# Regrouping layer 4's output blocks between the products of layer 3: 4, 4, 4 becomes 3, 9

### Which function is being tuned?

```python
x = windowed_attention(q, k, v)                 # 4 x 8 heads, 576 positions, window 64
x = x.transpose(0, 2, 1, 3).reshape(2304, 512)
h = max(x @ w1, x @ w2, x @ w3)                 # layer 1: 512 -> 768
y = h @ w_out                                   # layer 2: 768 -> 512
h = y @ w_in                                    # layer 3: 512 -> 2048
g = where(h >= 1, h, where(h <= -1, 0, (h + 1) ** 2 / 4))
out = g @ w_out2                                # layer 4: 2048 -> 512
```

### What does the change do?

A period's twelve blocks stand in two groups, three behind product 0 and nine behind product 2, where there were three groups of four behind products 0, 2 and 4. Products 3 to 6 and the next period's product 0 follow each other directly. The making of g's output 1 moves from the end of its period to the start of the next (`larger`, `g_high`, `g_low`), its clamp of output 2 stays in the period, and `g` gets a third buffer, for which the staging area moves up. Part 3 of y's split (and part 4 on ScalarE) moves to the next period, with the others. Layer 4's weight split 3 moves from period 3 to period 2.

```diff
-BETWEEN = (4, 0, 4, 0, 4, 0, 0)
+BETWEEN = (3, 0, 9, 0, 0, 0, 0)
+
+G_AT = (0, 1, 0, 2)
...
-    g, at = place("g", [P, 2, MTOK], F32, at)
+    g, at = place("g", [P, 3, MTOK], F32, at)
...
# ScalarE
-            hi(gT[:, k, 0, :], g[:, k % 2, :]).then_inc(g_hi, 1)
+            hi(gT[:, k, 0, :], g[:, G_AT[k], :]).then_inc(g_hi, 1)
-        W4_IN = {1: 2, 3: 3, 10: 4, 11: 5, 12: 6, 13: 7}
+        W4_IN = {1: 2, 2: 3, 10: 4, 11: 5, 12: 6, 13: 7}
             if g_at > 0:
-                square(g_at - 1, 2)
+                g_high(g_at - 1, 1)
                 square(g_at - 1, 3)
...
             if g_at - 1 in Y_IN:
-                y_part(Y_IN[g_at - 1], 5)
-                y_part(Y_IN[g_at - 1], 6)
+                for m in (3, 4, 5, 6):
+                    y_part(Y_IN[g_at - 1], m)
...
+            if g_at in W3_IN:
+                for part in range(3):
+                    w3_parts(W3_IN[g_at], part)
             if ends is not None:
-                block_out(ends, 0)
-                block_out(ends, 1)
+                for b in range(4):
+                    block_out(ends, b)
             if g_at > 0:
                 copy(g_at, 2)
-            if g_at in W3_IN:
-                w3_parts(W3_IN[g_at], 0)
-                w3_parts(W3_IN[g_at], 1)
             square(g_at, 1)
-            g_high(g_at, 1)
-            if g_at in W3_IN:
-                w3_parts(W3_IN[g_at], 2)
-            if g_at in Y_IN:
-                y_part(Y_IN[g_at], 3)
-                y_part(Y_IN[g_at], 4)
+            if g_at == PERIODS - 1:
+                g_high(g_at, 1)
+            square(g_at, 2)
             if ends is not None:
-                for b in range(2, 5):
-                    block_out(ends, b)
+                block_out(ends, 4)
...
# VectorE
-            after(dve, g_lo, 4 * g_at + k - 1)
-            dve.tensor_tensor(g[:, k % 2, :], output(g_at, k), g_sq[:, k % 2, :], ALU.max).then_inc(g_done, 1)
+            after(dve, g_lo, 4 * g_at + (-1, -2, 1, 0)[k])
+            dve.tensor_tensor(g[:, G_AT[k], :], output(g_at, k), g_sq[:, k % 2, :], ALU.max).then_inc(g_done, 1)
             if g_at > 0:
+                larger(g_at - 1, 1)
                 clamp(g_at - 1, 3)
                 larger(g_at - 1, 2)
                 larger(g_at - 1, 3)
...
             add(g_at, 1)
             if g_at == 0:
                 add(g_at, 2)
             clamp(g_at, 1)
-            if g_at == 0:
-                clamp(g_at, 2)
-            larger(g_at, 1)
...
+            if g_at == PERIODS - 1:
+                larger(g_at, 1)
             if g_at > 0:
                 add(g_at, 2)
-                clamp(g_at, 2)
+            clamp(g_at, 2)
...
# GpSimd
             if g_at > 0:
+                g_low(g_at - 1, 1)
                 g_low(g_at - 1, 2)
                 g_low(g_at - 1, 3)
...
             if g_at - 1 in Y_IN:
-                for m in (4, 5, 6):
+                for m in (3, 4, 5, 6):
                     y_part(Y_IN[g_at - 1], m)
...
-            g_low(g_at, 1)
...
-            if g_at in Y_IN:
-                y_part(Y_IN[g_at], 3)
+        g_low(PERIODS - 1, 1)
```

More of the change, by code:

```diff
@@ L267, in attention_mlp_kernel @@
     h1s, H1S_END = place("h1s", [P, 2, 2, C1, MTOK], F32R, at)
-    stage, at = place("stage", [P, 3 * 2 * DM], F32, H1S_END)
+    RAW_AT = H1S_END + 4 * MTOK // 3
+    stage, at = place("stage", [P, 3 * 2 * DM], F32, RAW_AT)
     half, at = place("half", [P, 8], F32, max(at, A_END))
@@ L285, in attention_mlp_kernel @@
     g_sq, at = place("g_sq", [P, 2, MTOK], F32, at)
-    g, at = place("g", [P, 2, MTOK], F32, at)
-    assert at <= H1S_END
-    raw3, at = place("raw3", [P, 2, DM], F32, H1S_END)
+    g, at = place("g", [P, 3, MTOK], F32, at)
+    assert at <= RAW_AT
+    raw3, at = place("raw3", [P, 2, DM], F32, RAW_AT)
     raw4, at = place("raw4", [P, 2, DM], F32, at)
     s_sums, at = place("s_sums", [P, 4, 2 * P], F32, at)
-    assert at == H1S_END + 4 * 3 * 2 * DM
-    part_in, _ = place("part_in", [P, 2 * QB, DM], F32, H1S_END)
+    assert at == RAW_AT + 4 * 3 * 2 * DM
+    part_in, _ = place("part_in", [P, 2 * QB, DM], F32, RAW_AT)
     gT, at = place("gT", [P, 4, 2, MTOK], F32R, H_AT + KC * N * 4)
@@ L810, in _ @@
                 y_part(Y_IN[g_at], 2)
+            if g_at in W3_IN:
+                for part in range(3):
+                    w3_parts(W3_IN[g_at], part)
             if ends is not None:
-                block_out(ends, 0)
-                block_out(ends, 1)
+                for b in range(4):
+                    block_out(ends, b)
             if g_at > 0:
                 copy(g_at, 2)
-            if g_at in W3_IN:
-                w3_parts(W3_IN[g_at], 0)
-                w3_parts(W3_IN[g_at], 1)
             square(g_at, 1)
-            g_high(g_at, 1)
-            if g_at in W3_IN:
-                w3_parts(W3_IN[g_at], 2)
-            if g_at in Y_IN:
-                y_part(Y_IN[g_at], 3)
-                y_part(Y_IN[g_at], 4)
+            if g_at == PERIODS - 1:
+                g_high(g_at, 1)
+            square(g_at, 2)
             if ends is not None:
-                for b in range(2, 5):
-                    block_out(ends, b)
-        square(PERIODS - 1, 2)
+                block_out(ends, 4)
         square(PERIODS - 1, 3)
@@ L1001, in _ @@
             clamp(g_at, 1)
-            if g_at == 0:
-                clamp(g_at, 2)
-            larger(g_at, 1)
-            if ends is not None:
-                block_out(ends, 2)
-                block_out(ends, 3)
+            if g_at == PERIODS - 1:
+                larger(g_at, 1)
             if g_at > 0:
                 add(g_at, 2)
-                clamp(g_at, 2)
+            clamp(g_at, 2)
         clamp(PERIODS - 1, 3)
@@ L1083, in g_low @@
             pool.wait_ge(g_hi, 4 * g_at + k + 1)
-            lo(gT[:, k, 1, :], g[:, k % 2, :], gT[:, k, 0, :]).then_inc(g_lo, 1)
+            lo(gT[:, k, 1, :], g[:, G_AT[k], :], gT[:, k, 0, :]).then_inc(g_lo, 1)
         for j in range(2):
```

### What does the profiler show before the change?

How to read it: one execution, slowest core, us unless ns; L and a number is a source line. 1 busy time by engine, 2 the same in 40 slices (tenths; PEclk the granted TensorE clock), 3 DMA queues, 4 the chain that set the end, 5 groups by cost and what they waited for, 6 DMA issues and landing times.

```text
span 748.9 us, 12712 instructions
## 1 busy us (share of the span) xinstructions
PE 740.1 (99%) x4731; PEld 656.1 (88%) x4731; DVE 329.1 (44%) x744; ACT 331.7 (44%) x795; POOL 310.2 (41%) x239
## 2 busy tenths in 40 slices
PE   7999999999999999999999999999999999999997
PEld 6998888888888888999989898989989898898986
DVE  3642342143222023353156743656765473367334
ACT  6854453444420201454255553464554455345332
POOL 5741221112110520565066852675775275267221
PEclk9999999999999999999999999999999999999999
DMA  9752321121102100110011020011220004001302
GB/s 339 259 179 80 113 88 59 60 87 29 30 1 83 58 1 1 56 56 0 0 57 30 28 85 1 1 71 42 64 78 2 1 0 165 5 2 57 113 1 84
DMA packets 24040, 46.18 MB, mean 62 GB/s; under 512 B 2224, under 2 KB 3632, under 8 KB 23984
## 3 DMA queue, kind: packets, MB, share of 16 engines
q1 hardware_dynamic: 23552, 44.93, 17.6%
q10 hardware_dynamic: 432, 0.49, 0.2%
HBM read 37.55 MB, written 7.86 MB: 61 GB/s over the span
## 4 chain that ended last, share of the span: by engine, by line
PE 97%; DVE 1%; ACT 1%; DMA 0%; issue 0%; POOL 0%; SPq 0%; DVEq 0%; ACTq 0%
PE wide L537 30%; PE wide L616 26%; PE bank L596 24%; PE wide L569 10%; PE bank L523 3%; PE wide L499 2%; PE bank L508 2%; DMA q<-q_dram 0%; ACT prob L638 0%; DVE part_in L966 0%; PE wide L544 0%; DVE prob L851 0%; POOL prob L1028 0%; ACT safe L647 0%; ACT pT L653 0%
## 5 line engine op out<-in xcount | busy, mean ns | idle before, releaser
L537 PE MATMUL wide<-xT,w 128*128 128x512 f32 (+1 forms) x1080 | 234.7, 373 | 0.0
L537 PEld LDWEIGHTS wide<-xT,w 128*128 128x128 f32 x1080 | 186.4, 188 | 34.7 <-issue 2.1
L616 PE MATMUL wide<-w4s,gT 128*128 128x512 f32 x864 | 210.1, 392 | 0.0
L596 PE MATMUL bank<-yT,w3s 128*128 128x384 f32 x1008 | 188.2, 337 | 0.8 <-issue 0.8
L616 PEld LDWEIGHTS wide<-w4s,gT 128*128 128x128 f32 x864 | 161.2, 188 | 31.1
L596 PEld LDWEIGHTS bank<-yT,w3s 128*128 128x128 f32 x1008 | 178.2, 188 | 6.8 <-issue 1.1
L1020 POOL TENSOR_TENSOR gT<-g,gT 128x384 fp32r<-128x384 f32 x96 | 106.6, 1121 | 177.2 <-ACT gT L633 177.2
L759 ACT ACTIVATE g_sq<-g_sq,half 128x384 f32<-128x384 f32 x96 | 58.1, 615 | 125.5 <-DVE g_sq L953 125.1
L1028 POOL TENSOR_TENSOR prob<-prob,row_inv 128x512 f32<-128x512 f32 x36 | 38.1, 1063 | 152.7 <-DVE row_inv L857 152.6
L941 DVE TENSOR_TENSOR pu<-bank,pu 128x384 f32<-128x384 f32 x72 | 40.2, 558 | 137.5 <-PE bank L596 131.9
L871 DVE TENSOR_TENSOR h<-wide,h 128x512 f32<-128x512 f32 (+1 forms) x60 | 38.1, 635 | 95.0 <-PE wide L537 94.8
(11 more groups left out here) (54 smaller groups left out, 532.9 us busy)
## 6 DMA issues: line engine op xcount, KB each, us to landing
v<-v_dram SPq DMA_DIRECT2D x36, 256.0 KB, 4.2
raw<-w_dram SPq DMA_DIRECT2D x16, 512.0 KB, 3.6
h<-moe_w_dram SPq DMA_DIRECT2D x12, 384.0 KB, 6.1
k<-k_dram SPq DMA_DIRECT2D x16, 288.0 KB, 5.0
q<-q_dram SPq DMA_DIRECT2D x16, 256.0 KB, 4.2
part_dram<-o_sb SPq DMA_DIRECT2D x12, 256.0 KB, 2.2
part_in<-part_dram SPq DMA_DIRECT2D x2, 1536.0 KB, 7.2
out_dram<-part_in SPq DMA_DIRECT2D x11, 256.0 KB, 2.7
```

The costliest lines, as they stand in the source:

```text
L537: mm = pe.matmul(acc[gr % 2][:, 0:cols], w123[:, wp, w, kc, c * P:(c + 1) * P], xT[:, x_side(t), xp, kc, 0:cols], start=(kc == x == 0), st ...
L596: mm = pe.matmul(bank[:, 0:MTOK], w3s[j % HALF_F][:, wp, W_OF[m], kc * P:(kc + 1) * P], yT[:, m, yp, kc, :], start=(m in (0, 1, 3) and kc ...
L616: mm = pe.matmul(acc4[b], gT[:, k, gp, tb * P:(tb + 1) * P], w4s[pair_f(g) % HALF_F][:, wp, f, :], start=(first and x == 0), stop=(last an ...
```

### How long did it take before?

| | before |
|---|---|
| median of three runs | 751.05 us |
| profiled execution, its time | 750.74 us |
| profiled execution, its span | 748.9 us |
| TensorE (PE) busy | 740.1 us, 99% |
| VectorE / ScalarE / GpSimd busy | 44% / 44% / 41% |
| layer 3 products, L596 (1008 matmuls) | 188.2 us busy |
| layer 4 blocks, L616 (864 matmuls) | 210.1 us busy |
| share of TensorE in the chain that ended last | 97% |

### What did the forecast say?

The prediction took TensorE, busy 99% of the span, as the bound. From 751.05 us it took off 1.0 for switches and 0.8 for the wait and added 1.5 of new waits: 750.75, say 750.6 us, range 748.4 to 753.4 us.

### Faster or slower?

Change in run time: -0.31%.

The changed kernel took 748.21 us (median of eight runs, 747.90 to 750.27) against 750.99 us for the kernel before: ratio 0.9969, interval 0.996 to 0.9978. It is faster, by 0.22% to 0.40%. The forecast's bound of 0.3% lies inside that interval, and the median just past it.

What follows compares the result with a forecast made beforehand.

Steps and rivals of the forecast that it cites:

- bound of 0.3%: Whole kernel: limit between the forecast outcomes; faster by over 0.3% had chance 0.22, slower by over 0.3% had 0.26.
- The outcome held likeliest: Whole kernel: time within 0.3% of the kernel before, chance 0.52.
- 1.8 us of gains: Layers 3 and 4: 1.0 us from fewer group switches and 0.8 us from the one TensorE wait going away.
- New waits of about 1.5 us: Product 0 behind VectorE's last add and clamp: 0.3 to 0.8 us each in three or four periods splitting weights late.
- about 0.1 us between add and product 0: Before the next product 0: about 0.1 us now covers VectorE's add and clamp, where four blocks did before.
- The wait of 0.8 us may go: TensorE's one wait, 0.77 us: the earlier layer-4 weight split and later splits of y may take it away.
- A switch costs 0.04 us, 1.0 us in all: TensorE, layers 3 and 4: a group of blocks costs about 0.04 us beside its matmuls; two groups for three save 1.0 us.
- Copies and adds fit in one product's 1.05 us: Products 3 to 6 in one row: a copy or add from PSUM takes about 0.5 us, fitting one product's 1.05 us.

### Why was the prediction right in direction and too small in size?

The forecast was 750.6 us, a gain of under half a microsecond. Measured were 748.21 us against 750.99: ratio 0.9969, with an interval of 0.996 to 0.9978. The forecast range ended at 748.4 us, so the median fell 0.2 us outside it, though the ratio applied to the 751.05 us known then gives 748.7 us. The outcome held likeliest, no change beyond 0.3%, is missed by the point and not excluded by the interval. The forecast counted 1.8 us of gains and 1.5 us of new waits; in the changed stage the gains were 2.56 us and the new waits 0.16.

**The main cause of the gain** is that TensorE, which was never idle but for one wait, lost that wait and lost one of the three group starts per period (a group being a run of layer-4 blocks between products), and that the new order on the other engines brought almost no wait in return. Layers 3 and 4 (the stage that was changed) took 376.23 us from first to last matmul before and 373.83 us after, 2.39 us less: about 1.15 for the wait, 21 x 0.067 = 1.41 for the group starts (of the 23 periods with blocks, the first took the same in both kernels, and the last is counted with the end), less 0.16 given back at the end. Each part was also shown by itself: with the groups of 4, 4, 4 put back alone a period without waits took 15.640 us again instead of 15.573, and with the weight split alone moved in the kernel before the stage fell by 1.16 us.

**"New waits of about 1.5 us": this step failed.** The forecast was that VectorE's clamp, which stands before the last add, would be held by GpSimd's splits in three or four periods, and that product 0 would wait for the add. The mechanism is real, but the changed kernel does not meet it. In the period numbered 10 GpSimd's late split ends at 531.21 us by the trace, while the clamp begins at 531.19 us and takes its quiet 0.36 us; periods 11 and 12 are the same. In no period was the clamp before the last add held; 13 others were. With the weight split put back a period later, that clamp took 1.95 us and product 0 waited 1.07 us. With 1.3 us more of splits on GpSimd in three periods, it was held in one (1.45 us, product 0 waited 0.53 us), in another the instructions behind it were held and product 1 waited 0.61 us, and the stage grew by 1.84 us. The cover was too small in the forecast as well: it gave about 0.1 us between add and product 0, but holds of 0.42, 1.09 and 1.59 us in three runs made their period or periods only 0.14, 0.83 and 1.35 us longer, so some 0.25 us was covered. Adding up the durations on GpSimd's queue in those periods, instead of judging that the splits were "late", would have been the way to see it.

**"The wait of 0.8 us may go": right, and mis-sized.** It cost 1.15 us: product 0 started 0.94 us late by the distance of the starts (the profile lists 0.77 us, since it models the end of the matmul before), the six matmuls of that product took 1.14 us to the next group and not 1.04, and product 1 started another 0.1 us late, behind g that the held clamps had delayed. The earlier weight split alone removes it: with only that changed in the kernel before, the stage fell by 1.16 us, and with only that undone in the changed kernel it grew by 1.35 us. The later parts of y's split were not tried alone.

**"A switch costs 0.04 us, 1.0 us in all": right in kind, the term was too small.** It was read from the wide matmuls alone (2.76 against 2.72 us). The product matmuls pay as well: the first six behind a group of blocks lose 26 ns together, the first nine of the blocks 38 ns. The forecast took 0.175 us for a product matmul whatever the length of its row, and in two decimals the rows of 12 and of 18 can't show this. Three groups of four put back in the changed kernel gave 15.640 us for a period without waits against 15.573. But the price is one of starting a long group, not of each switch: six groups of two blocks took the same 15.640 us.

**"Copies and adds fit in one product's 1.05 us": right, as long as the order puts them first.** In the changed kernel's run of thirty product matmuls no start is late (5.23 us for 30). With the old order of the other engines and the new groups the kernel took 779.52 us: the maximum for g's output 1 (`larger`) stood before the last add. With all blocks in one group it took 805.34 us: ScalarE's copies stood behind its other work, which made 34 us of waits, and behind the longest of them the granted clock fell to 0.50, which cost about 10 us more.

**What the forecast did not name** is the end: the last period no longer has four blocks between its last products, so the low parts of g come late for the last blocks, and their run of 36 matmuls takes 8.59 us instead of 8.36. In a variant with groups of 3, 5 and 4 in the last period this loss was gone.

About 0.4 us of the 2.78 us between the medians lies outside the changed stage. That part was not tracked down: the stages before layer 3, whose instructions are the same, differed by up to 1.7 us between the thirteen traces.

### What carries over to other kernels?

Where the matrix engine is busy throughout, its order is worth tuning by the distance from one matmul start to the next, read from the trace at both kinds of boundary; the whole time here varied by more than the effect. Before closing up a row of dependent products, list for each the one operation on another engine that must fit in the product's time, and make sure that nothing stands before it which can be held by a third engine. Where two engines meet within a tenth of a microsecond, the outcome is luck: a clamp that began 0.05 us after a GpSimd instruction took 1.45 us, one that began 0.10 us before it took 0.36. And a long wait of the matrix engine can cost more than itself: behind waits of 2.5 us and more the granted clock here fell to half six times of seven, which added about 10 us to 34.

### What did the runs show of the hardware?

**A clamp from SBUF is held by GpSimd, a clamp from PSUM is not.** In the changed kernel, VectorE's clamp by the form of its input (duration in ns, min/median/max):

```profile
L951 DVE TENSOR_SCALAR g_sq<-pu x72: 351/363/1240, 372.2 to 735.7; 128x384 f32<-128x384 f32 x72
L951 DVE TENSOR_SCALAR g_sq<-bank x24: 550/558/558, 377.9 to 736.0; 128x384 f32<-128x384 f32 x24
```

The one from SBUF is the faster when alone and up to 3.4 times slower when not; the one from PSUM never passed 558 ns. Only 2 of these 24 met work of GpSimd, but in the run with the last add before the clamp 21 of 24 did, and none took over 559 ns. All 33 clamps from SBUF that took over 0.45 us in the trace before and all 13 in the trace after ended 0.21 to 0.23 us after the end of the GpSimd instruction under way when they began, so they seem to wait for that end. A clamp that began before the GpSimd instruction was not slowed (0.36 us at 735.75 us, with GpSimd's work from 735.88 us). The Trainium skill, GPSIMD Engine Reference, section Specifications, says that GpSimd shares its SBUF interfaces with VectorE, with contention for VectorE instructions in a 2-port mode or with two SBUF inputs. The trace agrees: the max of two SBUF tensors took 1.44 us at 414.77 us, beside GpSimd's split of y, and 0.55 us at 423.49 us with GpSimd idle, both in the changed kernel.

**A group start has a pattern.** Nine wide matmuls at 229, 233, 236, 224, 231, 236, 228, 233 and 231 ns, then a steady 227; six product matmuls at 171, 175, 178, 185, 176 and 181 ns, then a steady 173.5. It was the same to 1 or 2 ns in both kernels and their variants with rows of this length, at a granted clock of 1.00, where no wait fell into it. It comes back behind a small pause within a group too (0.1 us in the last 36 matmuls of the changed kernel), so a change from one kind of matmul to the other is not needed for it.

**Periods without a wait repeat to a nanosecond.** In two traces of the changed kernel, all periods but the first with blocks and the last took 15,573 or 15,574 ns. That made effects of 67 ns readable from one trace, where the medians of whole runs could not show even 1.16 us (the earlier weight split alone: ratio 0.9993, interval 0.9981 to 1.0005).

**A long wait can be followed by half the clock.** In the run with all twelve blocks in one group TensorE waited 3.56 us for a copy, from 514.56 to 518.13 us, and the granted clock was 0.50 (1.2 GHz) from 517.48 to 524.30 us; the product matmuls started 320 ns apart instead of 173.5. The same came behind five more waits of 2.5 to 3.1 us there, and not behind one of 2.50 us that ended at 539.49 us. In the two kernels compared the granted clock was 1.00 throughout layers 3 and 4.
